# Weaving the last attention groups with four dense steps, and storing the last rows tile by tile

### What does this kernel compute?

```python
# q, k, v: (4, 8, 576, 64); attention with a window of 128 keys and a linear bias
attn = softmax(where(mask, q @ k.T / 8 + bias, -1e9));  x = (attn @ v) as rows of (2304, 512)
h = x @ w_in                                  # 512 -> 2048
g = where(h >= 1, h, where(h <= -1, 0, (h + 1)**2 / 4))
x = g @ w_out                                 # 2048 -> 512
skip = x @ w_skip                             # one number per token
out = x                                       # where skip > 0: x + gate * expert(x), top 1 of 8
```

### Which lines change?

TensorE runs the first four first products each ahead of one of the last `turn` and `mix` pairs, where two of them stood between those pairs before; ScalarE and VectorE run the activation of these steps in the same order. Four weight blocks are split during attention, in groups 20 to 29, where eight were, in groups 13 to 34; blocks 4 to 11 are split in the four woven steps, lower part on VectorE, and the rest in dense steps 4 to 10. To allow this, `g_h` and `g_l` become one tile, `g_hl`, whose slots lie over the slots of `probs` in such an order that each is free in time. In the tail the three row tiles are stored one by one, each as soon as it is copied; the skip dot products of the first two tiles read the copied rows, that of the third reads its bank, and only the third copy waits for the dot products. TensorE's jump over the expert code becomes a compare-and-branch with a branch hint, placed before the last steps.

```diff
-        EARLY = {13 + 3 * b: b for b in range(8)}
+        EARLY = {20: 0, 23: 1, 26: 2, 29: 3}
+        BEGUN = 4
+        WOVEN = {f: range(4 + 2 * f, 6 + 2 * f) for f in range(BEGUN)}
+        DENSE_STEP = {f: range(3 * f, min(3 * f + 3, 32)) for f in range(BEGUN, 11)}
-        DENSE_STEP = {f: range(8 + 3 * f, min(11 + 3 * f, 32)) for f in range(8)}
...
# SyncE
-            store_rows(NCH - 1)
+            for j in range(TPC):
+                sp.wait_ge(s["x_copied"], TPC * (NCH - 1) + j + 1)
+                o = CT * (NCH - 1) + P * j
+                sp.dma_start(out[o:o + P, :], x_rows[:, j, 0:DM]).then_inc(s["x_stored"], 16)
...
# ScalarE
-                    if final:
-                        act.wait_ge(s["skip_done"], j + 1)
+                    if final and j == TPC - 1:
+                        act.wait_ge(s["skip_done"], TPC)
...
+            for f in range(BEGUN):
+                square(0, f)
+                if f < T_BACK:
+                    turned_out(NG - T_BACK + f)
+                g_upper(0, f)
+                for b in WOVEN[f]:
+                    w_upper(b)
...
# VectorE
+            mixed_out(NG - MIX_BACK)
+            denominators(NG - 1)
+            for f in range(BEGUN):
+                clip(0, f)
+                if f < T_BACK:
+                    turned_out(NG - T_BACK + f)
+                greater(0, f)
+                mixed_out(NG - PV_BACK + f)
+                for b in WOVEN[f - 1] if f else ():
+                    w_lower(b)
+            for b in WOVEN[BEGUN - 1]:
+                w_lower(b)
             dve.wait_ge(s["rest_in"], 32)
-            dense(0, None, True)
+            dense(0, None, True, BEGUN)
...
                     if j < TPC - 1:
-                        dve.wait_ge(s["rows_whole"], (TPC - 1) * (NCH - 1) + j + 1)
+                        dve.wait_ge(s["x_copied"], TPC * (NCH - 1) + j + 1)
                     else:
                         dve.wait_ge(s["l2_done"], NF * NCH)
+                    rows = ACC[j][:, :] if j == TPC - 1 else x_rows[:, j, 0:DM]
...
# TensorE
-            for i in range(NG, NG + PV_BACK):
-                if i - NG == 1:
-                    first_product(0, 0)
-                if i - NG == 2:
-                    pe.wait_ge(s["shifted"], HG * NG)
-                    first_product(0, 1)
-                attention(i)
+            for f in range(BEGUN):
+                first_product(0, f)
+                if f < T_BACK:
+                    turn(NG - T_BACK + f)
+                mix(NG - PV_BACK + f)
...
-            dense(0, None, 2)
+            for f in range(BEGUN - LAG):
+                for j in range(TPC):
+                    second_product(0, f, j)
+            dense(0, None, BEGUN)
...
+            over_experts = pe.mark_branch_hint_location()
             last_steps(NCH - 1, 0)
...
-            with pe.If(some_computed(pe) > 0):
+            pe.br_cmp(some_computed(pe), 0, "pe_end", "pe_experts", "IS_EQ").branch_hint(over_experts)
+            with nc.body("pe_experts", valid_engines=[mybir.EngineType.PE]):
```

More of the change, by code:

```diff
@@ L135, in build @@
         g_tmp, A_G, _ = at("g_tmp", [P, 2, CT], F32)
-        g_h, _, _ = at("g_h", [P, 4, CT], F32R)
-        g_l, _, _ = at("g_l", [P, 4, CT], F32R)
-        x_rows, _, _ = at("x_rows_sb", [P, TPC, XW], F32)
+        A_GS = top[0]
+        g_hl, _, _ = at("g_hl", [P, 4, 2, CT], F32R)
+        x_rows, A_ROWS, _ = at("x_rows_sb", [P, TPC, XW], F32)
         _, A_XT32, A_G_END = at("gate_place", [P, 3, DM], F32)
@@ L175, in build @@
         assert place <= A_XL_END
-        v_sb, _, place = at("v_sb", [P, VR, DM], F32, A_G)
-        probs, _, place = at("probs", [P, PZ, HG, KW], F32, place)
+        probs, _, place = at("probs", [P, PZ, HG, KW], F32, A_GS + 2 * 4 * CT)
+        assert HG * KW == 2 * CT and place == A_ROWS + 2 * 4 * CT
+        v_sb, _, place = at("v_sb", [P, VR, DM], F32, place)
         assert place <= A_G_END
@@ L407, in _ @@
                             load_expert(k, e, i)
-                sp.wait_ge(s["x_stored"], 32 + 32 * NCH)
-            sp.wait_ge(s["x_stored"], 16 + 32 * NCH)
+                sp.wait_ge(s["x_stored"], 32 * NCH + 16 * (TPC + 1))
+            sp.wait_ge(s["x_stored"], 32 * NCH + 16 * TPC)
         @block.gpsimd
@@ L453, in g_lower @@
                 after(pool, s["l2_done"], NF * c + f - 3)
-                nc.gpsimd.tensor_tensor(g_l[:, f % 4, :], g_tmp[:, f % 2, :], g_h[:, f % 4, :].bitcast(F32), ALU.subtract).then_inc(s["g_lo"], 1)
+                nc.gpsimd.tensor_tensor(g_hl[:, f % 4, 1, :], g_tmp[:, f % 2, :], g_hl[:, f % 4, 0, :].bitcast(F32), ALU.subtract).then_inc(s["g_lo"], 1)
             def write_lists(r):
@@ L513, in _ @@
                 pool.wait_ge(s["xg_cleared"], 1)
-                pool.wait_ge(s["x_stored"], 32 + 32 * NCH)
+                pool.wait_ge(s["x_stored"], 32 * NCH + 16 * (TPC + 1))
                 first = pool.value_load(plan[0:1, 0:1], min_val=0, max_val=E * N)
@@ L587, in gate_exp, with square, g_upper, dense @@
                 nc.scalar.activation(rt_b[:, :], rt_a[:, :], ACT.Exp).then_inc(s["probs_done"], 1)
-            def dense(c, r, following):
+            def square(c, f):
+                act.wait_ge(s["clipped"], NF * c + f + 1)
+                nc.scalar.activation(g_tmp[:, f % 2, :], g_tmp[:, f % 2, :], ACT.Square, bias=0.5, scale=0.5).then_inc(s["squared"], 1)
+            def g_upper(c, f):
+                act.wait_ge(s["g_done"], NF * c + f + 1)
+                after(act, s["l2_done"], NF * c + f - 3)
+                nc.scalar.activation(g_hl[:, f % 4, 0, :], g_tmp[:, f % 2, :], ACT.Copy).then_inc(s["g_hi"], 1)
+            def dense(c, r, following, begun=0):
                 if r is not None:
                     rows_out(r)
-                for f in range(NF):
-                    act.wait_ge(s["clipped"], NF * c + f + 1)
-                    nc.scalar.activation(g_tmp[:, f % 2, :], g_tmp[:, f % 2, :], ACT.Square, bias=0.5, scale=0.5).then_inc(s["squared"], 1)
+                for f in range(begun, NF):
+                    square(c, f)
                     blocks = DENSE_STEP.get(f, ()) if r is None else ()
@@ L597, in dense @@
                         w_upper(b)
-                    act.wait_ge(s["g_done"], NF * c + f + 1)
-                    after(act, s["l2_done"], NF * c + f - 3)
-                    nc.scalar.activation(g_h[:, f % 4, :], g_tmp[:, f % 2, :], ACT.Copy).then_inc(s["g_hi"], 1)
+                    g_upper(c, f)
                     if f == 11 and r is not None:
@@ L608, in dense @@
                     split_upper(c + 1, 1)
-            for i in range(NG + T_BACK):
+            for i in range(NG):
                 if i == NG - 12:
@@ L836, in slots, with clip, greater, dense @@
                 nc.vector.tensor_copy(slot[:, :], st[:, 0, :]).then_inc(s["slots_done"], 1)
[L838 to L844, removed]
+            def clip(c, f):
+                u = NF * c + f
+                dve.wait_ge(s["l1_done"], u + 1)
+                after(dve, s["g_lo"], u - 1)
+                nc.vector.tensor_scalar(g_tmp[:, f % 2, :], HB[f % 2][:, 0:CT], 1.0, -1.0, ALU.min, ALU.max).then_inc(s["clipped"], 1)
+            def greater(c, f):
+                dve.wait_ge(s["squared"], NF * c + f + 1)
+                nc.vector.tensor_tensor(g_tmp[:, f % 2, :], HB[f % 2][:, 0:CT], g_tmp[:, f % 2, :], ALU.max).then_inc(s["g_done"], 1)
+            def dense(c, r, following, begun=0):
+                for f in range(begun, NF):
+                    clip(c, f)
                     blocks = DENSE_STEP.get(f - 1, ()) if r is None else ()
@@ L847, in dense @@
                         w_lower(b)
-                    dve.wait_ge(s["squared"], u + 1)
-                    nc.vector.tensor_tensor(g_tmp[:, f % 2, :], HB[f % 2][:, 0:CT], g_tmp[:, f % 2, :], ALU.max).then_inc(s["g_done"], 1)
+                    greater(c, f)
                     if r is not None:
@@ L864, in dense @@
                     split_lower(c + 1, 1)
-            for i in range(NG + MIX_BACK):
+            for i in range(NG):
                 if i == 1:
@@ L883, in skip_scores @@
                     if j < TPC - 1:
-                        dve.wait_ge(s["rows_whole"], (TPC - 1) * (NCH - 1) + j + 1)
+                        dve.wait_ge(s["x_copied"], TPC * (NCH - 1) + j + 1)
                     else:
                         dve.wait_ge(s["l2_done"], NF * NCH)
+                    rows = ACC[j][:, :] if j == TPC - 1 else x_rows[:, j, 0:DM]
                     stand_alone(dve, s["dve_passed"])
                     nc.vector.tensor_tensor_reduce(
-                        out=TURNED[j][:, :], in0=ACC[j][:, :], in1=gates[E // 3][:, E % 3, :], scale=1.0, scalar=0.0, op0=ALU.mult, op1=ALU.add,
+                        out=TURNED[j][:, :], in0=rows, in1=gates[E // 3][:, E % 3, :], scale=1.0, scalar=0.0, op0=ALU.mult, op1=ALU.add,
                         accum_out=lg[:, (E + 1) * j + E:(E + 1) * j + E + 1]).then_inc(s["skip_done"], 1)
```

(4 more changed lines are left out.)

### Where does the old version spend its time?

How to read it: one execution, slowest core, us unless ns; L and a number is a source line. 1 busy time by engine, 2 the same in 40 slices (tenths; PEclk the granted TensorE clock), 3 DMA queues, 4 the chain that set the end, 5 groups by cost and what they waited for, 6 DMA issues and landing times.

```text
span 521.9 us, 11604 instructions
## 1 busy us (share of the span) xinstructions
PE 499.1 (96%) x4073; PEld 438.9 (84%) x4073; DVE 354.1 (68%) x1043; ACT 221.7 (42%) x584; POOL 217.0 (42%) x294
## 2 busy tenths in 40 slices
PE   4999889879999999999999999999999999999994
PEld 4777667769999999988999889998899998999982
DVE  3888879838732388844888547886458873588842
ACT  4999889837622422224322342222332233322221
POOL 5887767814322133334333243333343322433333
PEclk9999999999999999999999999999999999999998
DMA  8788786229000300021000201001010002100021
GB/s 267 232 252 285 276 306 196 78 94 351 1 2 0 121 2 0 2 60 39 21 0 0 60 0 60 0 0 40 20 60 0 0 0 60 62 3 0 0 62 63
DMA packets 22059, 40.15 MB, mean 77 GB/s; under 512 B 2800, under 2 KB 4208, under 8 KB 22016
## 3 DMA queue, kind: packets, MB, share of 16 engines
q1 hardware_dynamic: 21504, 39.51, 22.7%
q0 software_dynamic: 512, 0.08, 0.1%
HBM read 30.85 MB, written 8.74 MB: 76 GB/s over the span
## 4 chain that ended last, share of the span: by engine, by line
PE 91%; SPq 2%; issue 2%; POOL 1%; DVE 1%; DMA 1%; ACT 1%; DVEq 0%; ACTq 0%
PE bank L1008 13%; PE bank L1010 13%; PE bank L1009 13%; PE bank L1126 13%; PE bank L1127 13%; PE bank L1125 13%; PE both L1070 3%; PE bank L1039 3%; PE bank L1029 3%; PE both L1080 2%; DMA bias_edge<-in_base 1%; PE bank L1045 1%; POOL probs L428 1%; SPq L297 0%; SPq L295 0%
## 5 line engine op out<-in xcount | busy, mean ns | idle before, releaser
L454 POOL TENSOR_TENSOR g_l<-g_tmp,g_h 128x384 fp32r<-128x384 f32 x96 | 120.5, 1255 | 268.2 <-ACT g_h L601 253.9
L594 ACT ACTIVATE g_tmp<-g_tmp 128x384 f32<-128x384 f32 x96 | 50.3, 524 | 207.0 <-DVE g_tmp L844 206.8
L1008 PE MATMUL bank<-xt_h,win_h 128*128 128x384 f32 x384 | 129.8, 338 | 2.4 <-DVE g_tmp L849 2.4
L1010 PE MATMUL bank<-xt_h,win_l 128*128 128x384 f32 x384 | 129.5, 337 | 0.0
L1009 PE MATMUL bank<-xt_l,win_h 128*128 128x384 f32 x384 | 128.9, 336 | 0.0
L1127 PE MATMUL bank<-wout_h,g_l 128*128 128x512 f32 x288 | 113.7, 395 | 0.0
L1126 PE MATMUL bank<-wout_l,g_h 128*128 128x512 f32 x288 | 113.5, 394 | 0.0
L1125 PE MATMUL bank<-wout_h,g_h 128*128 128x512 f32 x288 | 112.5, 391 | 0.0
L844 DVE TENSOR_SCALAR g_tmp<-bank 128x384 f32<-128x384 f32 x96 | 52.9, 551 | 65.5 <-PE bank L1010 64.7
L754 DVE CUSTOM_DVE_ANT_0 both<-x_rows_sb,gates 128x512 f32<-128x512 f32 x90 | 96.6, 1114 | 0.0
L849 DVE TENSOR_TENSOR g_tmp<-bank,g_tmp 128x384 f32<-128x384 f32 x96 | 53.5, 558 | 53.4 <-ACT g_tmp L594 53.4
(11 more groups left out here) (80 smaller groups left out, 511.2 us busy)
## 6 DMA issues: line engine op xcount, KB each, us to landing
shifted_v<-in_v SPq DMA_DIRECT2D x19, 256.0 KB, 3.8
v_sb<-in_v SPq DMA_DIRECT2D x18, 256.0 KB, 4.0
out<-x_rows_sb SPq DMA_DIRECT2D x6, 768.0 KB, 3.7
q_sb<-in_q SPq DMA_DIRECT2D x17, 256.0 KB, 3.9
k_sb<-in_k SPq DMA_DIRECT2D x17, 256.0 KB, 5.1
win_raw<-in_w_in SPq DMA_DIRECT2D x4, 1024.0 KB, 8.7
wout_raw<-in_w_out SPq DMA_DIRECT2D x4, 1024.0 KB, 7.8
x_rows<-x_rows_sb SPq DMA_DIRECT2D x5, 769.5 KB, 5.1
```

Source lines behind the costliest of these rows:

```text
L454: nc.gpsimd.tensor_tensor(g_l[:, f % 4, :], g_tmp[:, f % 2, :], g_h[:, f % 4, :].bitcast(F32), ALU.subtract).then_inc(s["g_lo"], 1)
L1008: pe.matmul(dst, ah, bh, start=(i == 0), stop=False)
L1010: last = pe.matmul(dst, al, bh, start=False, stop=end)
```

### What were the times without the change?

| | |
|---|---|
| time, median of 3 runs | 527.0 us (522.93 to 527.54) |
| profiled execution | 523.52 us, span 521.9 us |
| TensorE matmuls busy | 499.1 us (96% of the span) |
| VectorE busy | 354.1 us (68%) |
| ScalarE busy | 221.7 us (42%) |
| GpSimd busy | 217.0 us (42%) |
| the chain that ended last | TensorE 91% |

### What did the forecast say?

TensorE, busy for 96% of the span, was taken to bound the kernel where the change acts. Terms 1.9 + 0.6 - 0.4 + 1.2 = 3.3 us, with the run spread considered, put the time at 522.8 us, between 519.0 and 526.0.

### What happened to the run time?

Faster: a run takes 1.0% less time than it did.

| | before | after |
|---|---|---|
| time, median of 4 runs each | 524.96 us | 518.69 us |
| ratio | | 0.9899, 95% interval 0.9856 to 0.9943 |
| profiled execution: span | 521.9 us | 517.8 us |

The change makes the kernel faster by 1.0%, about 5.3 us (0.6% to 1.4% by the interval). Against the 527.0 us of the first three runs of before, on which the forecast stood, the ratio gives 521.7 us. Every ratio here leaves out runs that lie over 1.5% above the fastest of their kernel, three runs of before in all.

The account below looks back on a forecast made before the run.

Parts of the forecast that it names:

- the tail at 1.2 us: After the last product: 1.8 us less landing for a 256 KB store, last row tile copied some 0.6 us later; 1.2 net.
- the seam: Between attention and dense chunks: TensorE waits of 3.1 us vanish, about 1.2 us comes back, giving 1.9 us.
- TensorE bounds the dense chunks: In the six dense chunks after attention TensorE never waits, so time can only come from seam and tail.
- gets one of 1.2 us back: Before the second products TensorE waits for VectorE's last copy to xt_all, behind the fourth step's clip, square and maximum: about 1.2 us.
- A weight block of ScalarE among the last exponentials: In the last attention groups, a block of 0.6 us between the exponentials goes, which gives about 0.6 us.
- Blocks that come late: Four blocks move to VectorE; those of w_in's third quarter become ready just when the ninth first product wants them: 0.4 us lost.
- The crowding that would have ended near 530 us: Weight blocks, clips and copies crowd VectorE in four woven steps, holding TensorE some 2 us each; slower by over 1%: 0.05.

### Why was the prediction right, and where its reasons were not?

The main cause of the measured fall of 1.0% is the weaving of the last attention groups with four dense steps: alone, with the tail of before, it made the kernel faster by 0.7% (0.4% to 1.0%). That kernel also has the moved weight blocks and the tiles placed anew, which by themselves changed nothing that was measured (ratios 1.002 and 0.9994). The new tail alone gave 0.5% (0.1% to 0.8%). The prediction named both, with the weave at 1.9 us and the tail at 1.2 us, and put the change's sum at 3.3 us; measured are 5.3 us, by the interval 3.0 to 7.6. The forecast was 522.8 us, between 519.0 and 526.0, and by the ratio the time is 521.7 us. What was sized too low is the seam: with the weight blocks its terms come to 1.9 + 0.6 - 0.4 = 2.1 us, and the weave alone measured 3.7 us (2.0 to 5.2). The sum counted TensorE's waits there and not the slow matmuls that mostly follow them.

- **TensorE bounds the dense chunks, so time comes only from the seam and the tail.** Right: behind the fifth first product the dense stage took 391.0 us before and 391.6 after.
- **The seam loses two waits, of 0.72 and 2.39 us, and gets one of 1.2 us back, which gives 1.9 us.** Right in mechanism: the returned wait took 1.33 us, for the copy to xt_all that now stands behind clip, square and maximum. Between the two profiled executions the stretch from the last denominators to the fifth first product fell from 21.0 to 19.0 us.
- **What the seam's term left out** is what the pause can cost behind itself. In two of the four profiles of kernels with the old seam (the kernel before as it was, with fewer early blocks, with the tiles placed anew, and with the new tail), the granted clock fell to 0.5, which is 1.2 GHz, late in TensorE's pause of 2.39 us, and the next matmuls took 0.32 us in place of 0.17. The stretch then took 22.4 and 23.8 us, against 21.0 before. With the woven seam (the changed kernel and four variants of it) it took 18.8 to 19.1 us in all five profiles, at a clock of 1.00.
- **How often that happens**, the rows could not show: the profile of before was one without the fall. It is not the usual case: its mean granted clock was 0.997, while over 74 timed runs of the four kernels with the old seam the median is 0.991, and 59 of them have 0.992 or less. Over 29 timed runs with the woven seam the median is 0.997, and 1 has 0.992 or less. An estimate from the two medians: 0.006 of 520 us is 3.1 us; with the 1.4 us that the profiles without a fall give (2.0 less 0.6), that makes 4.5 us, where the weave alone measured 3.7 (2.0 to 5.2). That the falls of the timed runs lie at the seam is shown by two profiles and else argued: the clock rose only in the kernels with the weave, and not with fewer blocks, the tiles placed anew or the new tail, each alone. "TensorE: Matmul & The Clock Gate" of the Trainium skill, in its Part 1, says that the number of slow matmuls at the start of a kernel differs from run to run of one kernel. The traces agree behind a pause in the midst of one: the same pause of 2.39 us was followed by none, by 9 and by 17 slow matmuls. The same page of the Trainium skill, section "Why this matters for your kernels", advises against longer pauses than this one between bursts of matmuls; here the shorter one cost the clock too, in two profiles of four, and the measurement decides.
- **A weight block of ScalarE among the last exponentials costs 0.6 us.** Right where it stands, and not shown as a gain in the time. From the denominators of attention group 27 to those of group 35 the four kernels with eight early blocks took 20.7 to 20.9 us, and the five with four blocks 19.7 us; two blocks fewer lie in that stretch, about 0.5 us each. In the timed runs it doesn't show. Giving the kernel before four early blocks in place of eight left its time as it was (ratio 1.002, 0.9984 to 1.0055; a late block cost that kernel 0.68 us at the seam), and giving the changed kernel eight again did not slow it (0.9878 to the kernel before, where the whole change had 0.9899). The whole stretch of groups 13 to 35 took from 57.1 to 60.9 us, 57.4 and 57.5 among them with eight blocks. The 3.0 us by which the profiles of before and after differ there must not be booked to the change. Why it took over 60 us in two of the four kernels with the old seam and in none of the five woven ones stays open in part. In the one with the tiles placed as in the change, 3.3 us of it ran at a granted clock of 0.51, behind a wait of 1.90 us. Placing the tiles so, with nothing else changed, left the time as it was (0.9994) and is not the reason. In these two TensorE's waits in the timeline sum to 4.5 and 3.6 us there, in the others to 1.3 to 2.6, and the longest of these waits end on nothing the profile shows.
- **Blocks that come late hold the ninth first product by 0.4 us.** Right: it waited 0.31 us for its lower part on VectorE, and its first matmul took 0.45 us where the next took 0.34. The dense stage lengthened by 0.6 us.
- **The last row tile is copied 0.6 us later, and a smaller store lands 1.8 us sooner, 1.2 us net.** The size was near (from the last product to the end 7.9 us before and 6.5 after in the two profiles, 0.5% for the new tail alone), but by luck: the step was wrong. Before, the store had landed 2.2 us ahead of the end; it did not set the end. Behind the read of the experts' flag, which VectorE writes 1.7 us after the last product before and 2.2 us after it now, the program ran on for 6.2 us before and for 4.2 us after. In between, every profile shows a packet of 16 KB of instructions on the DMA engines. It came 3.4 to 3.6 us after the read with one store of 768 KB, and 2.0 to 2.1 us with three stores, with or without the branch hint. From the packet to the end took 2.7 us in the five profiles without the hint, and 0.9, 1.1, 2.2 and 2.8 us in the four with it. So, as the profiles read, the cut store brought about 1.5 us, by what came behind it and not by its own landing, and the hint between nothing and 1.8 us. The timed runs are too coarse to part them: with the hint and one store the ratio was 0.9893 (0.9831 to 0.9954), with three stores and no hint 0.9903 (0.9875 to 0.993), against 0.9899 for both. That the packet is the code behind the jump is how I read it; no run shows which engine's code it was. The Trainium skill, "Runtime: NRT & Kernel Launch", section on instruction fetch mechanics, says that a taken branch to code that isn't yet held waits for a transfer of it. The traces have a transfer of instructions at that place, and agree so far.
- **The crowding that would have ended near 530 us** did not come: in the four woven steps of the profile after, TensorE did not wait until the last copy. It was near: VectorE's two weight blocks took 2.11 us, and ended 0.2 us after the next clip could have begun. With one block a step the clip began at once, and the returned wait was 1.12 us in place of 1.33.

### What carries over to other kernels?

A seam between two stages can be closed by letting work of the next stage run between the last pieces of the one before, with the consuming engines following in the same order. Price a pause of TensorE by what may follow it too: look at the granted clock of the windows behind it, in several profiles, and at the mean clock of every timed run, since one profile may show none of it. Before two profiles are subtracted, cut them into stages, and book to a change only what other kernels with and without that part repeat.

### What did the runs show of the hardware that was not expected?

- A pause of TensorE of 2.39 us, which began some 1.1 us after one of 0.72 us had ended, was followed by the full clock in two profiles and by half of it in two, for about 3 and 6 us. A wait of 1.1 to 1.3 us in the same place, in the five profiles with the woven seam, was followed by the full clock in all. The profile of the kernel before, at a mean clock of 0.997, was no typical run: 59 of 74 timed runs of kernels with that pause had 0.992 or less.
- The end of a short tail can hang on instructions rather than on data: with one store of 768 KB the program ended 2.2 us after the landing in the four profiles without the hint, and 0.4 us after it in the one with the hint. A packet of 16 KB of instructions that moved behind the store came 1.4 to 1.5 us sooner where the store was cut in three.
- After a wait of 0.31 us the first matmul took 0.45 us and the next 0.34; the next began 0.29 us behind the first, where 0.17 us is usual, so a short wait cost some 0.1 us more than its own length.
